# Chunked complex-decay attention: the preparation of all chunks made part of the chunk steps, three chunks at a time

**Trace summary.** How to read it: one execution, slowest core, us unless ns; L and a number is a source line. 1 busy time by engine, 2 the same in 40 slices (tenths; PEclk the granted TensorE clock), 3 DMA queues, 4 the chain that set the end, 5 groups by cost and what they waited for, 6 DMA issues and landing times. The chain is left out here.

```text
span 1024.9 us, 15439 instructions
## 1 busy us (share of the span) xinstructions
PE 896.1 (87%) x5646; PEld 802.0 (78%) x5647; DVE 513.6 (50%) x734; ACT 446.5 (44%) x656; POOL 208.6 (20%) x194
## 2 busy tenths in 40 slices
PE   0059699999999664799999949999999999999998
PEld 0015499999999323677878839999999999999998
DVE  6967555656564275111111105655555555555554
ACT  6696733434343440010110115565555555555554
POOL 8760234444442242122212200000000000000000
PEclk9999689999999885899999969999999999999999
DMA  9000112323230705144554120010101010100000
GB/s 382 32 0 0 32 48 70 115 69 115 69 116 17 293 8 238 32 154 167 212 219 163 38 62 16 9 39 8 40 9 39 9 39 9 39 8 24 1 24 24
DMA packets 23073, 76.52 MB, mean 75 GB/s; under 512 B 2706, under 2 KB 14996, under 8 KB 19700
## 3 DMA queue, kind: packets, MB, share of 16 engines
q1 hardware_dynamic: 20852, 69.23, 18.8%
q0 software_dynamic: 2176, 6.69, 2.1%
HBM read 63.32 MB, written 12.59 MB: 74 GB/s over the span
## 5 line engine op out<-in xcount | busy, mean ns | idle before, releaser
L1350 PE MATMUL ps_ffn<-x_hi,w_ffn_hi 128*128 128x384 f32 x384 | 129.3, 337 | 2.6 <-DVE tb L1324 1.4
L1350 PE MATMUL ps_ffn<-w_ffn_hi,g_hi 128*128 128x384 f32 x384 | 130.2, 339 | 1.4 <-DVE g_lo L1332 1.4
L1352 PE MATMUL ps_ffn<-x_hi,w_ffn_lo 128*128 128x384 f32 x384 | 128.9, 336 | 0.0
L1351 PE MATMUL ps_ffn<-x_lo,w_ffn_hi 128*128 128x384 f32 x384 | 128.9, 336 | 0.0
L1351 PE MATMUL ps_ffn<-w_ffn_lo,g_hi 128*128 128x384 f32 x384 | 128.4, 334 | 0.0
L1352 PE MATMUL ps_ffn<-w_ffn_hi,g_lo 128*128 128x384 f32 x384 | 128.3, 334 | 0.0
L1324 DVE SCALAR_TENSOR_TENSOR tb<-tb,ps_ffn 128x384 f32<-128x384 f32 x128 | 65.2, 551 | 112.3 <-ACT tb L1275 112.3
L1125 ACT ACTIVATE hid<-ps_moe 128x512 f32<-128x512 f32 x32 | 19.1, 597 | 185.9 <-PE ps_moe L1175 185.9
L1175 PEld LDWEIGHTS ps_moe<-xT,w_expert 128*128 128x128 f32 x768 | 90.8, 197 | 6.5 <-issue 2.5
L1271 ACT ACTIVATE tb<-tb 128x768 f32<-128x768 f32 x64 | 54.2, 847 | 90.0 <-DVE tb L1318 90.0
L1175 PE MATMUL ps_moe<-xT,w_expert 128*128 128x128 f32 x768 | 91.0, 280 | 2.1 <-issue 2.1
(11 more groups left out here) (186 smaller groups left out, 1642.4 us busy)
## 6 DMA issues: line engine op xcount, KB each, us to landing
w_expert<-w_in SPq DMA_DIRECT2D x16, 1536.0 KB, 9.8
qk<-qk_in SPq DMA_DIRECT2D x24, 384.0 KB, 3.3
cos<-a_re_in SPq DMA_DIRECT2D x4, 1152.0 KB, 12.2
sin<-a_im_in SPq DMA_DIRECT2D x4, 1152.0 KB, 14.5
v<-v_in SPq DMA_DIRECT2D x24, 192.0 KB, 3.1
x_all<-x_sb SPq DMA_DIRECT2D x4, 1152.0 KB, 5.5
xg<-x_all SPq DMA_DIRECT2D x24, 192.0 KB, 2.4
out<-ob SPq DMA_DIRECT2D x24, 192.0 KB, 1.9
```

What stands on the lines that cost most here:

```text
L1350: pe.matmul(out_ap, l_hi, r_hi, start=start, stop=False)
L1351: pe.matmul(out_ap, l_hi, r_lo, start=False, stop=False)
L1352: return pe.matmul(out_ap, l_lo, r_hi, start=False, stop=stop)
```

**Starting point.**

| what | value |
|---|---|
| median of 3 runs (lowest to highest) | 1024.11 us (1021.35 to 1028.06) |
| the profiled execution's own time, and its span | 1026.63 us, 1024.9 us |
| busy: PE / DVE / ACT / POOL | 896.1 / 513.6 / 446.5 / 208.6 us |
| first and last score matmul of the chunk steps | at 127.1 and 329.9 us |
| TensorE's mean granted clock | 0.953 |

**Task.**

```python
# batch 4, heads 8, sequence 768, head_dim 48, all fp32
mag = np.sqrt(a_re * a_re + a_im * a_im)
scale = np.minimum(mag, 0.999) / (mag + 1e-06)
a_re_n, a_im_n = a_re * scale, a_im * scale
for t in range(S):
    ar, ai = a_re_n[:, :, t, :, None], a_im_n[:, :, t, :, None]
    new_re, new_im = ar * S_re - ai * S_im, ar * S_im + ai * S_re
    S_re, S_im = new_re + einsum('bhd,bhe->bhde', k[:, :, t], v[:, :, t]), new_im
    y[:, :, t] = einsum('bhd,bhde->bhe', q[:, :, t], S_re)
```

**Change tried.** Eight units of three chunks take the place of the whole-sequence preparation. Before the first chunk only unit 0 is made ready, and part of units 1 and 2. The rest is spread over the chunk steps: the work on one unit runs over seven of them, and `phase(n)` says which part of which unit belongs to step n. The angle sums, the log sums and the carry of the state now share one PSUM bank; the loops are written out. ScalarE changes its function table twice in every three steps. The magnitude comes from ln(a_re) + 0.5 ln(1 + tan^2); POOL computes the square of the tangent. The carry from chunk to chunk is gathered from rows by small transfers and multiplied on DVE, where TensorE summed half chunks before. In each step TensorE does two groups of transposes of the next chunk after the scores, then the state products, then the third group.

The core of the diff (removed lines are seen in the listing above; "..." marks what is left out):

```diff
+    def phase(n):
+        return (n + 1) % UC, (n + 4) // UC
...
+    def square(w):
+        pool.wait_ge(tan_ok, w + 1)
+        pool.tensor_tensor(vk[w % 2][:], im_t[w % 3][:], im_t[w % 3][:], ALU.mult).then_inc(tan_sq, 1)
...
+    def load_decay(w):
...
+        sp.dma_start(re_t[w % 3][:].rearrange("p u n -> p (u n)"), unit(a_re, w)).then_inc(re_in[w % 3], 16)
...
+        sp.dma_start(im_t[w % 3][:].rearrange("p u n -> p (u n)"), unit(a_im, w)).then_inc(im_in[w % 3], 16)
...
+    def log_re(w):
...
+        act.activation(wk[w % 2][:], re_t[w % 3][:], ACT.Ln).then_inc(ln_re, 1)
+        act.wait_ge(ln_re, w + 1)
+        act.activation(vk[w % 2][:], wk[w % 2][:], ACT.Exp, scale=-1.0).then_inc(inv_re, 1)
...
+    def log_tan(w):
+        act.wait_ge(tan_sq, w + 1)
+        act.activation(vk[w % 2][:], vk[w % 2][:], ACT.Ln, bias=1.0).then_inc(ln_sq, 1)
+    def log_norm(w):
+        act.wait_ge(ln_mag, w + 1)
+        act.activation(vk[w % 2][:], wk[w % 2][:], ACT.Exp, scale=-1.0).then_inc(inv_mag, 1)
+        act.wait_ge(inv_mag, w + 1)
+        act.activation(vk[w % 2][:], vk[w % 2][:], ACT.Ln, bias=1.0, scale=1e-6).then_inc(ln_norm, 1)
...
+    def decays(n):
+        w, r = n // UC, n % UC
+        act.wait_ge(l_sum, n + 1)
...
+        act.activation(decay[w % 2][:, r, 0], psP, ACT.Exp)
+        act.activation(decay[w % 2][:, r, 1], psP, ACT.Exp, scale=-1.0).then_inc(e_ok, 1)
...
+    def angle(w):
+        act.wait_ge(tan_sq, w + 1)
+        act.activation(im_t[w % 3][:], im_t[w % 3][:], ACT.Arctan).then_inc(theta_ok, 1)
...
+    def absolute(w, part):
+        act.wait_ge(th_frac, UC * w + part.stop)
...
+        act.activation(cos[w % 2][:, part], frac[w % 2][:, part], ACT.Abs).then_inc(th_abs, 1)
+    def rotation(w, part, abs_done):
+        c, s, f = (t[w % 2][:, part] for t in (cos, sin, frac))
+        act.wait_ge(th_abs, abs_done)
+        act.activation(c, c, ACT.Sin, bias=half_pi[:], scale=-TWO_PI).then_inc(cos_ok, 1)
+        act.activation(s, f, ACT.Sin, scale=TWO_PI).then_inc(trig_ok, 1)
...
+    log_re(1)
+    square(0)
+    log_tan(0)
+    log_norm(0)
+    log_tan(1)
+    for n in range(UC):
+        decays(n)
+    carry_exp(0)
+    log_norm(1)
+    act.preload_act_table_set(TRIG)
+    act.wait_ge(cdone, 7)
+    angle(0)
+    angle(1)
+    absolute(0, slice(0, 1))
+    rotation(0, slice(0, 1), 1)
+    absolute(0, slice(1, UC))
+    rotation(0, slice(1, UC), 2)
     act.preload_act_table_set(LOG_EXP)
...
+    for n in range(NT):
+        k, w = phase(n)
+        more = n + 1 < NT
+        if k == 0:
+            if w < NU:
+                decays(UC * w)
+            if w + 2 < NU:
+                log_re(w + 2)
+            if w < NU:
+                decays(UC * w + 1)
+            if w + 1 < NU:
+                log_tan(w + 1)
+        if k == 1:
+            if 0 < n and w + 1 < NU:
+                log_norm(w + 1)
+            if w < NU:
+                carry_exp(w)
+                absolute(w, slice(0, 2))
+            if n == 0:
+                log_re(3)
+        if k == 2:
+            if w < NU:
+                absolute(w, slice(2, UC))
+                rotation(w, slice(0, UC), 2 * w + 2)
+            if w + 1 < NU:
+                angle(w + 1)
+                act.preload_act_table_set(LOG_EXP)
...
+        if k == 1 and w < NU:
+            act.preload_act_table_set(TRIG)
...
+    def tangent(w):
+        dve.wait_ge(inv_re, w + 1)
+        dve.wait_ge(im_in[w % 3], 16 * (w // 3 + 1))
+        dve.tensor_tensor(im_t[w % 3][:], im_t[w % 3][:], vk[w % 2][:], ALU.mult).then_inc(tan_ok, 1)
...
+    def log_mag(w):
+        dve.wait_ge(ln_sq, w + 1)
+        dve.scalar_tensor_tensor(wk[w % 2][:], vk[w % 2][:], 0.5, wk[w % 2][:], ALU.mult, ALU.add).then_inc(ln_mag, 1)
...
+    def log_ratio(w):
+        dve.wait_ge(ln_norm, w + 1)
+        dve.wait_ge(low_ok, w + 1)
+        dve.scalar_tensor_tensor(re_t[w % 3][:], wk[w % 2][:], LOG_CAP, vk[w % 2][:], ALU.min, ALU.subtract)\
+           .then_inc(logr_ok, 1)
+    def wrap(n):
+        w, r = n // UC, n % UC
+        dve.wait_ge(th_sum, n + 1)
+        dve.tensor_scalar(turns[:], psP, MAGIC, MAGIC, ALU.add, ALU.subtract).then_inc(th_round, 1)
+        dve.wait_ge(th_round, n + 1)
+        dve.tensor_tensor(frac[w % 2][:, r], psP, turns[:], ALU.subtract).then_inc(th_frac, 1)
...
+    def carry(w):
+        rows = UC - g_first(w)
+        dve.wait_ge(ge_in, ge_count(w + 1))
+        if w:
...
+        dve.tensor_tensor(g_mid[0:rows], g_rows[0:rows, 0], g_rows[0:rows, 1], ALU.mult).then_inc(g_prod, 1)
+        dve.wait_ge(g_exp, w + 1)
+        dve.wait_ge(g_prod, w + 1)
+        for part in range(2):
+            op = dve.tensor_tensor(g_both[0:rows, :, part], heads_of(g_mid[0:rows]), heads_of(g_rows[0:rows, 2]),
+                                   ALU.mult)
+        op.then_inc(g_pre, 1)
...
+    for n in range(NT):
+        k, w = phase(n)
+        mask(n)
+        if k == 0:
+            if w + 1 < NU:
+                lowest(w + 1)
+        if k == 1 and w < NU:
+            wrap(UC * w + 1)
+        if k == 2:
+            if w + 2 < NU:
+                tangent(w + 2)
+            if w < NU:
+                carry(w)
+        if n == 0:
+            log_mag(2)
+        if n % NC < CK:
+            advance(n)
+        if k == 0 and w + 1 < NU:
+            log_mag(w + 1)
+        if k == 2 and w < NU:
+            carry_turned(w)
+            if w + 1 < NU:
+                highest(w + 1)
+        if n + 2 < NT:
+            rotate_q(n + 2)
+        if k == 0 and w < NU:
+            wrap(UC * w)
+        if k == 1:
+            if w < NU:
+                wrap(UC * w + 2)
+            if w + 1 < NU:
+                log_ratio(w + 1)
...
+    def log_sums(n):
+        w, r = n // UC, n % UC
+        pe.wait_ge(logr_ok, w + 1)
+        if r:
+            pe.wait_ge(e_ok, n)
+        elif w:
+            pe.wait_ge(g_ok, w)
+        pe.matmul(psP, tri_l[:], re_t[w % 3][:, r], start=True, stop=True).then_inc(l_sum, 1)
...
+    def angle_sums(n):
+        w, r = n // UC, n % UC
+        pe.wait_ge(theta_ok, w + 1)
...
...
+    def carry_turn(w):
+        rows = UC - g_first(w)
+        pe.wait_ge(g_pre, w + 1)
+        pe.wait_ge(th_frac, UC * w + UC)
+        for h in range(H):
+            mm = pe.transpose(psG[0:2 * D, h * rows:(h + 1) * rows],
+                              g_both[0:rows, h].rearrange("p r d -> p (r d)"), ident[0:rows, 0:rows])
+        mm.then_inc(g_tr, 1)
...
+    def step(n):
+        b, c, par = n // NC, n % NC, n % 2
+        k, w = phase(n)
+        more = n + 1 < NT
         for hh in range(2):
             pe.wait_ge(qk_ok, n * 4 + 2 * hh + 2)
+            if n:
+                pe.wait_ge(masked, 2 * n - 1 + hh)
             for h in range(4 * hh, 4 * hh + 4):
+                mm = pe.matmul(psA[hh][:, h % 4 * P:(h % 4 + 1) * P], qkT[par][:, 1, h], qkT[par][:, 0, h],
                                start=True, stop=True)
             mm.then_inc(score, 1)
+        if k == 0 and w < NU:
+            log_sums(UC * w + 1)
+        if k == 1 and w < NU:
+            angle_sums(UC * w + 1)
+        if more:
+            turn(n + 1, range(2))
+        pe.wait_ge(v_in[par], 16 * (n // 2 + 1))
         if c < CK:
+            pe.wait_ge(kv_read, kv_index(n))
             for h in range(H):
+                mm = pe.matmul(psKV[0:2 * D, h * D:(h + 1) * D], krot[par][:, h].rearrange("p r d -> p (r d)"),
+                               v_t[par][:, h * D:(h + 1) * D], start=True, stop=True)
             mm.then_inc(kv_sum, 1)
         if more:
+            turn(n + 1, (2,))
+        if k == 0 and w < NU:
+            log_sums(UC * w + 2)
+        if k == 1 and w < NU:
+            angle_sums(UC * w + 2)
+        if k == 2 and w < NU:
+            carry_turn(w)
         if c:
+            pe.wait_ge(state_ok, b * CK + c)
+        if n:
+            pe.wait_ge(y_ok, n)
         for h in range(H):
             if h % 4 == 0:
                 pe.wait_ge(masked, 2 * n + h // 4 + 1)
+            mm = pe.matmul(psY[:, h * D:(h + 1) * D], att[:, h], v_t[par][:, h * D:(h + 1) * D],
                            start=True, stop=(c == 0))
             if c:
+                mm = pe.matmul(psY[:, h * D:(h + 1) * D], qkT[par][:, 0, h], state[c % 2][:, h],
                                start=False, stop=True)
+            if h == H // 2 - 1:
+                if more:
+                    turn(n + 1, (3,))
+                if k == 0 and w < NU:
+                    angle_sums(UC * w)
+                if k == 2 and w + 1 < NU:
+                    log_sums(UC * w + UC)
         mm.then_inc(y_sum, 1)

```

More of the change, by code:

```diff
@@ L23 @@
 NT = B * NC
-GR = NC + 1
+UC = 3
+NU = NT // UC
 INV2PI = 1.0 / (2.0 * math.pi)
@@ L65, in attention @@
     state = [sb(f"state{i}", [2 * D, H, D]) for i in range(2)]
-    gT = sb("gT", [2 * D, B, H, GR])
+    g_rows = sb("g_rows", [UC, 3, DM])
+    g_mid = sb("g_mid", [UC, DM])
+    g_both = sb("g_both", [UC, H, 2, D])
```

(277 more changed lines are left out.)

278 lines of the change are left out of this document (106 added, 172 removed).

**Forecast.** TensorE was taken to bound the steps, DVE close behind: 20 steps at 10.9 us and four at 8.8 make 253 us; after first scores at 48 us, attention ends near 301, 35 us earlier, total 990 us, between 972 and 1016.

**Effect.** The kernel now needs 2.0% more time.

The changed kernel takes 1044.68 us (median; 1043.34 to 1045.78) against 1024.07 us before (the median of four executions; with three it was 1024.11): slower by 2.0%, ratio 1.0198 with a 95% interval of 1.0162 to 1.0234. The profiled execution took 1043.34 us, its span is 1041.6 us, TensorE's mean granted clock 0.916 (before 0.953).

The account below looks back on a forecast made before the run.

Parts of the forecast that it names:

- The preparation in front: Before the first score matmul: most preparation leaves the front, first scores at 48 us, 79 us earlier.
- The load of the engines: In the chunk steps: DVE 5.3 plus about 3.6, with carry 9.2 us a step; ACT from 3.5 to about 8.0.
- TensorE's added work: In the chunk steps: angle sums add 1.5 us a step, with small transposes TensorE comes near 10.3 us.
- The failed step: In the chunk steps: TensorE still first, DVE close behind; 10.9 us for each of 20 steps with preparation.
- The way to the other side: In the steps: exchanges through one PSUM bank stall TensorE, its clock falls; 13.2 us a step, 1036 us; slower 0.10.

**Why the prediction was wrong.**

**The main cause.** The kernel became 2% slower because its chunk steps grew from 8.8 to 12.4 us, 83 us over 23 steps, more than the 67 us that the shorter preparation gave. The carry is the set of factors with which the state passes from one chunk to the next; DVE multiplies it in one step of every three, and TensorE then transposes it. The largest part of the 83 us is TensorE's clock and the wait that sets it off: in five steps TensorE waited 3.5 to 4.5 us (19.8 us in all) for the small multiplications of the carry on DVE, and ran the next 15 to 18 us at about half speed. The mean granted clock in the steps was 0.84; 0.16 of 285.9 us are 46 us of full-speed time lost, against 4 us in the steps before. Clock and waits together are thus, as an estimate from these rows, 19.8 + 42 or about 62 of the 83 us. A second estimate gives 57: with the carry's multiplications one step earlier and 8 useless matmuls (1.9 us) in each of the seven steps with a carry, the clock was full and the steps took 241.9 us, 229 without the useless work, where the changed kernel took 285.9. The other 21 to 26 us are left for the work added to TensorE and smaller things. Two more runs show the cause. With the carry's multiplications moved to the end of the step before and nothing else changed, the kernel took 1008.6 us: 36 us less, and 1.6% faster than the kernel of before. With the multiplications left where they were but useless matmuls in TensorE's wait it took 1019.4 us: the time in front of the carry was spent all the same, and 25 us came back, with the clock at 0.97.

**The preparation in front.** The prediction had the first scores at 48 us, 79 us earlier; they came at 59.8 us, 67.3 us earlier. The direction was right and the term was too large by 12 us. What was left out: the three log sums and exponentials of the second unit and its first angle sum stand ahead of the first scores in TensorE's order. The last transposes of the first chunk were copied at 49.7 us, so these sums account for 10 of the 12 us.

**The load of the engines.** DVE was given 9.2 us a step and ACT 8.0; they were busy 192.0 and 154.7 us in 23 steps, 8.3 and 6.7. That neither would be full was right. TensorE's added work was sized well: 1.5 us a step was reckoned, and three steps of the changed kernel without a wait and at the full clock took 28.6 us, where the kernel before took 24.1 over the same three, 1.5 us more a step.

**The failed step** is the one that made 10.9 us out of these sums for each of the 20 steps with preparation, by taking TensorE as first and nearly always at work at the full clock. From score to score these 20 steps took 257 us (59.8 to 316.8 us), 12.9 us each. A sum of busy times says nothing of where in a step a result is ready. The carry was entered as a small addition to DVE's load, but on DVE it stands behind the tangent (1.35 us), and the tangent's end starts POOL's square, beside which the carry's two multiplications took 3.54 us instead of the 1.0 us of the two carries without a square beside them; and TensorE's transposes of the carry stand before the outputs. A list of what each engine does in order in that step, with durations, would have shown the wait. With the carry's multiplications moved one step ahead, 23 steps took 252.4 us, 11.0 each, as forecast (253 us in all), but that agreement is in part luck: four stretches at half speed are in it (mean clock 0.92), which the forecast did not have, and at the full clock the steps took 229 us by the estimate above, 10.0 each.

**The way to the other side** was named: log sums, angle sums and carry go to and fro between TensorE, DVE and ACT through one PSUM bank, TensorE stalls, its clock falls, 13.2 us for each of the 20 steps and 1036 us in all. That is what happened, at 12.9 us and 1044.7 us; the 12 us by which the first scores came later than forecast more than cover the difference. Of the three exchanges it named only one made TensorE wait: 19.8 of its 21.1 us of waiting were for the carry, and none for the log and angle sums, and the carry was late by DVE's order and beside POOL's square, not by the shared bank. The way got a chance of 0.10 only. The low clock at the start of the old steps (0.50 for 18 us) was used as a price and not read as a warning that this kernel's steps lose it readily.

**The order of transposes and state products** is a minor part. With the state products first again and all else as changed, the kernel took 1035.1 us, ratio 1.0104 (1.0071 to 1.0138) to before, where the changed one has 1.0198 (1.0162 to 1.0234). How these 10 us arise was not taken apart. The two profiled executions differ little in waits and clock, but the one with the state products first was among the slower of its kernel (1039.6 us). Over all executions the mean granted clock is higher with the state products first (0.923 to 0.942) than in the changed kernel (0.916 to 0.925), which points to the clock for at least part of the 10 us; why the order should change it is open.

**What stays open.** With the carry's multiplications one step earlier the clock still fell four times in the steps without a long wait (1.35 us at most; 0.92 in the mean). Eight useless matmuls ahead of the carry's transposes kept it full and made 997.8 us, so these falls cost time and depend on what TensorE does there. What exactly brings them on was not taken apart: a wait of 1.26 us in one step brought no fall, one of 0.16 us did in one step and did not in another, and the useless matmuls added work and shortened the waits (from 2.8 to 0.3 us for the copy of the carry's transposes) at once.

**What to carry to other kernels.**

When work is moved into a loop whose TensorE is busy without a gap, write down for each engine the order within a step, and look for the one small result that TensorE will meet before it is ready: the five waits made up 19.8 us themselves, and the low clock of the steps cost, by estimate, some 46 us more. Place such a result one step ahead, on the engine that makes it, and, where VectorE makes it, away from a large GpSimd operation: here that stretched two multiplications from 1.0 to 3.54 us. To tell a wait's own cost from that of the clock, fill the wait with useless matmuls and time the kernel again.

**What the hardware showed that was not expected.**

- Behind each of five waits of 3.5 to 4.5 us TensorE was at the lower clock for 15 to 18 us (0.54 to 0.56 granted), though it was busy all that time. The Trainium skill, "TensorE: Matmul & The Clock Gate", section "HAM oscillation — how this bites in real kernels", describes loops in which a wait in every round brings the half rate back in every round; the trace agrees, one fall behind each of the five waits.
- With the carry's multiplications one step earlier the clock also fell where TensorE had been busy and waited only 0.16 us; in the changed kernel it fell once without a wait (0.54 from 314.0 to 321.5 us). Useless matmuls, 8 in every third step ahead of the carry's transposes, made the kernel with the early carry faster by 10.8 us (1008.6 to 997.8).
- Two multiplications of two or three rows by 384 columns on DVE took 1.0 us with POOL's square out of the way and 3.54 us in each of the five steps where it ran beside them. Moving them away moved the delay: a multiplication of the state that then ran beside the square took 2.10 us, where it had taken 0.78. The Trainium skill, "GPSIMD Engine Reference", section "1. Specifications", says that GpSimd shares its SBUF interfaces with VectorE and contends with its instructions that have two inputs in SBUF; the traces agree, by a factor of 3.5 for the two and 2.7 for the third.
